# Second mixture: relu's rows kept once in f32, turned once, and split into two parts on the way out of PSUM

### Which function is being tuned?

```python
def _moe2_ref(x, w_gate, w1, w2):          # N, D, E, F = 3072, 384, 8, 1024, all float32
    logits = x @ w_gate
    expert_idx = np.argmax(logits, axis=1)
    ...
    for e in range(E):
        mask = expert_idx == e
        xe = x[mask]
        h = np.maximum(xe @ w1[e], 0.0)
        ye = h @ w2[e]
        out[mask] = gate_w[mask, None] * ye
```

### What does the change do?

The rows behind relu are kept as one f32 tile `[128, 1024]` in place of two fp32r parts. ACT writes it from PSUM; DVE's instruction for the low part of the rows is gone, and so is the fp32r copy of the identity. PE turns eight 128x128 blocks of f32 in place of sixteen of fp32r. The turned blocks lie in two PSUM banks in place of four. ACT writes the high part of the turned `h` from a bank, and DVE then makes the low part from the same bank less that high part, one half behind the other; before, both parts were plain copies out of separate banks. PE's waits change with it: the transposes wait for ACT's rows only, half by half, and the second product waits for the low part alone.

```diff
@@ -1262,9 +1262,8 @@
     w1p = mem.w1p
     xg = mem.at("routed_x", [PT, 2, DM], F32, AFTER2)
     xT = mem.at("routed_xt", [PT, 2, 2, KC, PT], F32R, mem.after)
-    rows = mem.at("routed_h_rows", [PT, 2, F], F32R, mem.after)
+    rows = mem.at("routed_h_rows", [PT, F], F32, mem.after)
     yo = mem.at("routed_y", [PT, 2, DM], F32, mem.after)
-    ident_r = mem.at("ident_r", [PT, PT], F32R, mem.after)
     marks = mem.at("marks", [PT, 4], F32, mem.after)
     now_in = mem.at("gather_now", [PT, 2], U32, mem.after)
     now_out = mem.at("scatter_now", [PT, 2], U32, mem.after)
@@ -1276,7 +1275,7 @@
     x_bank = banks[0][:, 0:DM].rearrange("p (k i) -> p k i", k=KC)
     h_bank = [banks[1][:, :], banks[2][:, :]]
 
-    t_bank = [[banks[3 + 2 * part + g][:, :].rearrange("p (f i) -> p f i", i=PT) for g in range(2)] for part in range(2)]
+    t_bank = [banks[3 + g][:, :].rearrange("p (f i) -> p f i", i=PT) for g in range(2)]
     y_bank = banks[7][:, 0:DM]
     TERMS = ((HI, HI), (HI, LO), (LO, HI))
 
@@ -1300,9 +1299,9 @@
         w1_hi, w1_lo, w2_hi, w2_lo, x_turned, x_hi, x_lo = map(
             sem, ("routed_w1_hi", "routed_w1_lo", "routed_w2_hi", "routed_w2_lo", "routed_x_turned", "routed_x_hi",
                   "routed_x_lo"))
-        h_done, rows_hi, rows_lo, h_turned, h_hi, h_lo, y_done, y_scaled, index_in, index_out, ident_set = map(
-            sem, ("routed_h_done", "routed_rows_hi", "routed_rows_lo", "routed_h_turned", "routed_h_hi", "routed_h_lo",
-                  "routed_y_done", "routed_y_scaled", "index_in", "index_out", "ident_r_set"))
+        h_done, rows_placed, h_turned, h_hi, h_lo, y_done, y_scaled, index_in, index_out = map(
+            sem, ("routed_h_done", "routed_rows_placed", "routed_h_turned", "routed_h_hi", "routed_h_lo",
+                  "routed_y_done", "routed_y_scaled", "index_in", "index_out"))
         block = ctx.enter_context(nc.Block())
 
         @block.sync
@@ -1382,15 +1381,16 @@
                 if behind:
                     act.wait_ge(h_turned, i)
                 for g in range(2):
-                    nc.scalar.activation(rows[:, HI, g * BANK:(g + 1) * BANK], h_bank[g], ACT.Relu).then_inc(rows_hi, 1)
+                    nc.scalar.activation(rows[:, g * BANK:(g + 1) * BANK], h_bank[g], ACT.Relu).then_inc(rows_placed, 1)
                 if more:
                     x_high(i + 1, 1 - par)
 
                 split_high(i, par, raw2, w2p, w2_in, y_done, i + 1, w2_hi, 1)
                 act.wait_ge(h_turned, i + 1)
+                if behind:
+                    act.wait_ge(y_done, i + 2)
                 for g in range(2):
-                    last = nc.scalar.activation(hT[:, HI, g * (FT // 2):(g + 1) * (FT // 2), :], t_bank[HI][g], ACT.Copy)
-                last.then_inc(h_hi, 1)
+                    nc.scalar.activation(hT[:, HI, g * (FT // 2):(g + 1) * (FT // 2), :], t_bank[g], ACT.Copy).then_inc(h_hi, 1)
 
             act.sem_inc(w1_hi, 1)
             x_high(0, 0)
@@ -1399,10 +1399,7 @@
         @block.vector
         def _(dve):
             dve.sem_inc(y_scaled, 1)
-            dve.sem_inc(rows_lo, 1)
             dve.sem_inc(x_lo, 1)
-            nc.vector.tensor_copy(ident_r[:, :], ident[:, :]).then_inc(ident_set, 1)
-
             def split_low(i, raw, parts, hi_done, done, mark):
                 new = dve.value_load(change_i[0:1, bass.ds(i, 1)], min_val=0, max_val=1)
                 side = dve.value_load(side_i[0:1, bass.ds(i, 1)], min_val=0, max_val=1)
@@ -1432,20 +1429,15 @@
             def step(i, par, more, behind):
                 if more:
                     split_low(i + 1, raw1, w1p, w1_hi, w1_lo, 2)
-                for g in range(2):
-                    dve.wait_ge(rows_hi, 2 * i + g + 1)
-                    last = nc.vector.scalar_tensor_tensor(
-                        out=rows[:, LO, g * BANK:(g + 1) * BANK], in0=h_bank[g], scalar=0.0,
-                        in1=rows[:, HI, g * BANK:(g + 1) * BANK].bitcast(F32), op0=ALU.max, op1=ALU.subtract)
-                last.then_inc(rows_lo, 1)
                 if more:
                     x_low(i + 1, 1 - par)
                 split_low(i, raw2, w2p, w2_hi, w2_lo, 3)
                 if behind:
                     scale(i - 1, 1 - par)
-                dve.wait_ge(h_turned, i + 1)
                 for g in range(2):
-                    last = nc.vector.tensor_copy(hT[:, LO, g * (FT // 2):(g + 1) * (FT // 2), :], t_bank[LO][g])
+                    half = slice(g * (FT // 2), (g + 1) * (FT // 2))
+                    dve.wait_ge(h_hi, 2 * i + g + 1)
+                    last = nc.vector.tensor_tensor(hT[:, LO, half, :], t_bank[g], hT[:, HI, half, :].bitcast(F32), ALU.subtract)
                 last.then_inc(h_lo, 1)
 
             dve.sem_inc(w1_lo, 1)
@@ -1458,8 +1450,6 @@
             pe.sem_inc(y_done, 2)
             pe.sem_inc(x_turned, 2)
             pe.sem_inc(h_done, 1)
-            pe.wait_ge(ident_set, 1)
-
             def turn(i, par):
 
                 pe.wait_ge(x_in[par], 8 * (i - par) + 16)
@@ -1470,7 +1460,6 @@
 
             def second(i):
                 side = pe.value_load(side_i[0:1, bass.ds(i, 1)], min_val=0, max_val=1)
-                pe.wait_ge(h_hi, i + 1)
                 pe.wait_ge(h_lo, i + 1)
                 pe.wait_ge(w2_lo, i + 1)
                 pe.wait_ge(y_scaled, i + 1)
@@ -1485,7 +1474,8 @@
                 side = pe.value_load(side_i[0:1, bass.ds(i, 1)], min_val=0, max_val=1)
                 pe.wait_ge(w1_lo, i + 1)
                 pe.wait_ge(x_lo, i + 2)
-                pe.wait_ge(rows_lo, i + 1)
+                if behind:
+                    pe.wait_ge(rows_placed, 2 * i)
                 terms = [(k, a, b) for k in range(KC) for a, b in TERMS]
                 for n, (k, a, b) in enumerate(terms):
                     for g in range(2):
@@ -1497,11 +1487,13 @@
                     turn(i + 1, 1 - par)
                 if behind:
                     second(i - 1)
-                pe.wait_ge(rows_lo, i + 2)
-                for part in range(2):
-                    for f in range(FT):
-                        last = nc.tensor.transpose(t_bank[part][f // (FT // 2)][:, f % (FT // 2), :].bitcast(F32R),
-                                                   rows[:, part, f * PT:(f + 1) * PT], ident_r[:, :])
+                if behind:
+                    pe.wait_ge(h_lo, i)
+                for f in range(FT):
+                    if f % (FT // 2) == 0:
+                        pe.wait_ge(rows_placed, 2 * i + f // (FT // 2) + 1)
+                    last = nc.tensor.transpose(t_bank[f // (FT // 2)][:, f % (FT // 2), :], rows[:, f * PT:(f + 1) * PT],
+                                               ident[:, :])
                 last.then_inc(h_turned, 1)
 
             turn(0, 0)
```

### What did one profiled run look like?

How to read it: one execution, slowest core, us unless ns; L and a number is a source line. 1 busy time by engine, 2 the same in 40 slices (tenths; PEclk the granted TensorE clock), 3 DMA queues, 4 the chain that set the end, 5 groups by cost and what they waited for, 6 DMA issues and landing times. The chain is left out here.

```text
span 2498.1 us, 41032 instructions
## 1 busy us (share of the span) xinstructions
PE 2275.3 (91%) x14038; PEld 2187.3 (88%) x14039; DVE 1159.0 (46%) x2533; ACT 742.3 (30%) x1293; POOL 188.4 (8%) x176
## 2 busy tenths in 40 slices
PE   0378778999999999999999999999999999599998
PEld 0266667899999999999999999999999999488897
DVE  6899998544433333333333333333333322665433
ACT  5576675422111111111111112111111122344322
POOL 0000000011010010110100101101101000122221
PEclk9887787899999999999999999999999999799999
DMA  3022221100000000000000000000000011423210
GB/s 128 26 72 78 63 72 47 49 27 26 0 26 0 26 25 0 25 25 0 25 0 25 25 0 25 25 0 25 0 25 26 0 45 58 165 87 134 82 41 19
DMA packets 44716, 96.80 MB, mean 39 GB/s; under 512 B 4101, under 2 KB 26651, under 8 KB 44640
## 3 DMA queue, kind: packets, MB, share of 16 engines
q1 hardware_dynamic: 40672, 84.97, 10.0%
q0 software_dynamic: 3968, 10.82, 1.3%
HBM read 161.83 MB, written 10.81 MB: 69 GB/s over the span
## 5 line engine op out<-in xcount | busy, mean ns | idle before, releaser
L998 PE MATMUL bank<-x_parts,w_hi 128*128 (+1 forms) x3072 | 782.8, 335 | 0.1
L883 ACT ACTIVATE h_hi<-bank 128x384 fp32r<-128x384 f32 x512 | 250.2, 492 | 1249.5 <-PE bank L998 1249.4
L998 PEld LDWEIGHTS bank<-x_parts,w_hi 128*128 128x128 f32 x3072 | 553.8, 188 | 0.2 <-DVEq L920 0.2
L952 DVE SCALAR_TENSOR_TENSOR h_lo<-bank,h_hi 128x384 fp32r<-128x384 f32 x512 | 284.2, 557 | 576.2 <-ACT h_hi L883 576.2
L998 PE MATMUL bank<-x_parts,w_lo 128*128 (+1 forms) x1536 | 513.6, 334 | 0.0
L1010 PE MATMUL bank<-w_hi,h_hi 128*128 128x384 f32 x1536 | 513.3, 334 | 0.0
L1010 PE MATMUL bank<-w_hi,h_lo 128*128 128x384 f32 x1536 | 513.1, 334 | 0.0
L1010 PE MATMUL bank<-w_lo,h_hi 128*128 128x384 f32 x1536 | 513.0, 334 | 0.0
L972 DVE SCALAR_TENSOR_TENSOR mixed<-bank,gate,mixed 128x384 f32 (+1 forms) x336 | 207.6, 618 | 442.4 <-PE bank L1010 442.4
L998 PEld LDWEIGHTS bank<-x_parts,w_lo 128*128 128x128 f32 x1536 | 288.7, 188 | 0.0
L1010 PEld LDWEIGHTS bank<-w_hi,h_hi 128*128 128x128 f32 x1536 | 288.3, 188 | 0.0
(11 more groups left out here) (199 smaller groups left out, 2019.1 us busy)
## 6 DMA issues: line engine op xcount, KB each, us to landing
routed_w_raw<-in_moe_w SPq DMA_DIRECT2D x64, 1536.0 KB, 6.6
w_raw<-in_moe_w SPq DMA_DIRECT2D x32, 768.0 KB, 6.0
q_k<-in_qk SPq DMA_DIRECT2D x24, 512.0 KB, 3.7
decay<-in_a SPq DMA_DIRECT2D x20, 528.0 KB, 5.0
v_rows<-in_v SPq DMA_DIRECT2D x24, 192.0 KB, 2.4
mixed_rows<-mixed SPq DMA_DIRECT2D x4, 1152.0 KB, 4.6
decay<-in_a SPq DMA_DIRECT2D x4, 432.0 KB, 4.7
routed_x<-mixed_rows,gather_now POOLq DMA_INDIRECT x31, 3.1
```

The costliest lines, as they stand in the source:

```text
L883: nc.scalar.activation(h_parts[par][0][:, c, :], h_bank[c], ACT.Relu).then_inc(h_hi, 1)
L952: nc.vector.scalar_tensor_tensor(out=h_parts[par][1][:, c, :], in0=h_bank[c], scalar=0.0, in1=h_parts[par][0][:, c, :].bitcast(F32), op0=A ...
L998: last = nc.tensor.matmul(h_bank[c].rearrange("p (u s) -> p u s", u=SUB), w1_parts[half][w][:, k, c * PT:(c + 1) * PT], mem.x[:, bass.ds(b ...
```

### How long did it take before?

| what | value |
|---|---|
| time, median of 3 | 2504.05 us (2500.06 to 2504.4) |
| the profiled execution | 2499.81 us, span 2498.1 us |
| PE busy | 2275.3 us, 91% of the span |
| DVE busy | 1159.0 us, 46% |
| ACT busy | 742.3 us, 30% |
| mean granted TensorE clock | 0.957 of full speed |
| routed mixture, first transpose of `x` to the end | 2153.20 to 2498.1 us |

### Faster or slower?

New time over old: 0.9935, so faster.

| what | before | after |
|---|---|---|
| time, median | 2502.06 us (2499.66 to 2504.4, 4 runs) | 2485.65 us (2481.96 to 2487.92, 4 runs) |
| ratio | | 0.9935, 95% interval 0.9922 to 0.9948 |
| the profiled execution | 2499.81 us, span 2498.1 us | 2487.49 us, span 2485.6 us |
| routed mixture, first transpose of `x` to the end | 344.90 us | 326.44 us |

The kernel is 16.4 us faster (2502.06 - 2485.65). In the two traces the routed mixture is 18.5 us shorter (344.90 - 326.44), but it also begins 6.0 us later (at 2159.16 in place of 2153.20), behind code that the change doesn't touch.

The account below looks back on a forecast made before the run. The prediction took PE to set the time where the change acts. It summed 2504 - 14 (transposes) - 6 (wait) - 1 (slow running) + 2 (serial split) = 2485 us and predicted 2484 us, between 2475 and 2493.

Parts of the forecast that it names:

- The main cause: Steady slots on PE: eight f32 transposes of h replace sixteen fp32r, saving 0.44 us in each of 31 slots, 14 us.
- 6 us of the transposes' wait come back: PE's transposes no longer wait for DVE's low part of the rows (8.5 us over 6 slots); 6 us expected back.
- first term: The saving from halving PE's transposes of h: 0.44 us in each of 31 slots, 14 us.
- The serial split adds 2 us: Low part of h waits for ACT's high part: uncovered in slot 0, the last and behind new w2, costing 2 us.
- Perhaps 1 us from PE running slower after two waits: PE ran slower for a while after two of the waits for DVE; removing them might save 1 us more.
- The feared case: f32 transposes at twice fp32r's price, split holding PE 2 us at some seven expert changes: 2512 us; slower chance 0.03.

### Why was the prediction right, and where its sum was not?

The prediction summed to 2485 us and gave 2484 us (2475 to 2493); 2485.65 us was measured. The main cause it named, half as many transposes, is the largest part of the gain. That the number is so near is partly luck: it started from 2504 us, where the median of the kernel before came out at 2502.06, so it forecast a gain of 19 to 20 us where 16.4 was measured (15.2 in a second session, 2500.28 to 2485.11). Some of its terms were wrong and offset each other.

**The main cause: TensorE turns half as many blocks of `h`.** The engine sets the time of the routed mixture, and in its steady slots it never idles. Eight f32 transposes advance it by 0.79 us where sixteen fp32r ones took 1.32, and a slot fell from 10.00 to 9.50 us. That is 31 x 0.50 = 15.5 us; the time measured fell by 16.4. The prediction took 0.11 us for an f32 transpose from the three of `x`, and 0.44 us a slot, 14 us; as the price of a slot this was right and slightly low. But 15.5 beside 16.4 is no proof that the slot explains the whole gain, because the slots' saving doesn't arrive whole. With VectorE's pass over the rows and the wait for it put back into the kernel after, the cheaper transposes shortened the routed mixture by 344.90 - 334.95 = 10.0 us and the median by 9.8. With the low part's transposes left out of the kernel before, and nothing else changed, it was 12.7 and 12.9 us (2487.84 us). The remaining 8.5 us of the mixture's 18.5 came with the removal of the pass and the wait (5.3 us by the medians). So the transposes are the main cause, with 10 to 13 us. With each block turned twice and all else as in the kernel after, the time was back at 2500.39 us, ratio 0.9997 to the kernel before, although its slots (10.38 us) were 0.38 us longer than before's: here too some 11 us came from the rest of the change.

**"6 us of the transposes' wait come back": a wrong account, with a size that fits by luck.** The wait of 8.5 us did vanish, but beside it 7.0 us of other waits appeared: those before the first products grew by 3.1 us and those before the second by 3.9. PE's idle time in the routed mixture fell by only 1.2 us. Read from the two profiles alone, the wait seems to have moved, and that is the wrong reading. The run with only the low part's transposes left out gained 12.7 us in the routed mixture, where its shorter slots (9.30 us) promised 21.0. PE's waits rose from 14.4 to 20.6 us in that run, mostly at slots that bring a new expert: a faster TensorE comes sooner to work that VectorE hasn't finished. Taking VectorE's pass over the rows away is what paid this back: with the pass and the wait put back into the kernel after, the routed mixture took 334.95 us for 326.44. With the pass put back and no wait it took 331.33. So the pass and the wait for it were worth 8.5 us once the transposes were cheap (a different quantity from the old wait, which was 8.5 us too), roughly half by the wait (3.6) and half by VectorE's time (4.9). These are differences of single traces, in which one product group that runs slowly by chance is 1.6 us; by the medians they are 5.3 us in all and 3.9 for the pass alone. The wait alone, then, was worth 2.0 to 3.6 us and not 6. The prediction counted the wait and overlooked both the new waiting that its own first term makes and the time that DVE gets back.

**"The serial split adds 2 us": the size was about right, the place only in part.** The prediction expected 0.6 us each in slot 0 and in the last slot, and the rest behind a new `w2`. (It counted 4.8 us of PE work as cover in the other slots, the sum of two durations; from start to start it is 4.43, which is still enough.) It was tested with VectorE copying a low part out of banks of its own, filled once in slot 0, beside ScalarE; this leaves out the right low part. In the last slot the second product waits 2.10 us with the serial split and 1.53 us with the parallel one, which is 0.57. Over the whole mixture the parallel split was 0.6 us shorter, in spite of 0.8 us of extra transposes, so the serial one costs about 1.4 us. The waits of the second products did double, from 4.4 to 8.3 us, and the split is not the reason: they were 7.9 us with it made parallel. They belong to DVE's queue behind a new expert. The timeline of DVE and PE in the kernel after at such a slot shows it:

```profile
2195.78 3.36 DVE L1410 TENSOR_TENSOR routed_w<-routed_w_raw,routed_w  x1 [0.21 <-issue]
...
2199.12 0.61 DVE L1427 TENSOR_SCALAR routed_y<-bank,routed_gate 128x384 f32<-128x384 f32 x1
...
2199.65 1.28 DVE L1440 TENSOR_TENSOR routed_h<-bank,routed_h 128x512 fp32r<-128x512 f32 x2
...
2201.07 4.50 PE L1468 MATMUL bank<-routed_w,routed_h 128*128 x24 [0.56 <-DVE routed_h L1440]
```

The weights' split of 3.36 us, the scaling and the low part of `h` follow each other without a gap, and PE waits for the end of that row. ACT had the high part ready at 2197.10 (1.09 us from 2196.01), long before.

VectorE must follow ScalarE here because it subtracts the high part that ScalarE writes. The common bank is a second reason. The Trainium skill, PSUM — Partial Sum Buffer, section "PSUM bank collisions raise a hardware error", says that ScalarE and VectorE may not read one bank's same 32 partitions at once. No run here shows that; the two reads were kept ordered, or on separate banks, in all of them.

**"Perhaps 1 us from PE running slower after two waits": the size is right, the reason loose.** The slow groups of the kernel before behind the waits at 2189 and 2329 us are gone after, but the kernel after has one of 7.17 us for 4.41 behind a wait of 2.87 us, and its very first product took 7.14. The granted clock from 2178 to 2186 us was 0.60 of full speed, so partly at 1.2 GHz and partly at 2.4. Counted over the routed mixture, products and transposes that ran slowly took some 6.4 us more than steady ones before and 5.6 after (an estimate from the two timelines of PE), 0.8 us less, and in the second trace of the kernel after it was another 0.7 us less. PE's busy time fell by 17.3 us, which leaves 17.3 - 15.5 = 1.8 us for this and for the waits' edges. Nothing was run to part these, and the slow groups don't repeat from one execution to the next.

**The feared case** was an f32 transpose at twice the price of an fp32r one. The added ones cost 0.11 us each against 0.08. Nor did the serial split hold PE up by 2 us at each new expert: apart from slot 0 (2.87 us) and the last (2.10), the second products waited 3.3 us together, 0.77 at most.

### What carries over to other kernels?

Where one engine sets the time, take work off it first, and price that by start-to-start distances in a steady stretch of the trace. Then ask which other engine it will now meet sooner: here half the transposes alone promised 21.0 us and gave 12.7, and relieving VectorE in the same slots was worth another 5 to 8.5. A wait that seems to have moved from one place to another between two profiles may be two effects of equal size; putting each part back alone tells them apart. And where a run that undoes the main part lands exactly on the old time, check that it restores the old price too: here it put back dearer transposes, and other parts of the change covered the difference.

### What did the runs show of the hardware that was not expected?

- A transpose of a 128x128 f32 block costs only about a quarter more than one of fp32r: 0.099 us each in a row of eight (0.79 / 8) and 0.104 in a row of sixteen (1.67 / 16, from 2403.92 to 2405.59), against 0.080 for fp32r in a row of eight (0.64 / 8) and 0.083 in a row of sixteen (1.32 / 16). That of fp32r in a row of eight agrees with the Trainium skill, TensorE: Matmul & The Clock Gate, section "Back-to-back issue gap", which gives about 81 ns a matmul for 128 columns in a stream of loads and matmuls.
- The routed mixture began between 2152.67 and 2160.31 us in eight traces, though the work ahead of it was the same in all. That scatter of 7.6 us is half of the change's effect, and a stage's own length was the steadier measure: 326.4 and 326.8 us in the two traces of the kernel after.
- The same group behind the same wait runs at full clock in one execution and not in the next. The last second product stood behind a wait of 1.53 or 2.10 us in all eight traces; it took 4.43 us in four of them and 6.00 to 6.03 in the other four. With the kernel after it was 4.43 us once (granted clock 1.00) and 6.01 once (0.72), behind 2.10 us both times.
